# Eight instead of four output steps among the next attention's first tiles, and three instead of two heads rotated before the MLP

**Trace summary.** The page is one execution under the profiler, slowest core; times in us unless marked ns, Lnnn a source line. Parts: engine busy times, 40 slices in busy tenths (PEclk is TensorE's granted clock), DMA queues, the critical chain, the costliest instruction groups (busy, mean ns, idle before and its releaser), DMA issues.

```text
span 507.0 us, 16115 instructions
## 1 busy us (share of the span) xinstructions
PE 448.3 (88%) x6834; PEld 342.1 (67%) x6834; DVE 382.8 (76%) x744; ACT 255.9 (50%) x621; POOL 204.4 (40%) x238
## 2 busy tenths in 40 slices
PE   7788798779998999969999899979999799979996
PEld 5334455669984455859996355769996355769995
DVE  3799888989848899759756899769856899816440
ACT  1243757155555466246554566335464565527451
POOL 1264676645324455403232446604224355703221
PEclk9796889999999699999999799999999799999999
DMA  7896302345471022436280122254461111200011
GB/s 256 273 360 213 121 12 90 131 144 170 125 226 48 2 97 96 126 113 201 81 269 12 48 96 80 89 167 146 136 213 67 48 55 58 83 4 1 0 49 47
DMA packets 21656, 57.73 MB, mean 114 GB/s; under 512 B 2640, under 2 KB 6736, under 8 KB 19280
## 3 DMA queue, kind: packets, MB, share of 16 engines
q1 hardware_dynamic: 21584, 56.71, 34.3%
HBM read 42.55 MB, written 4.72 MB: 93 GB/s over the span
## 4 chain that ended last, share of the span: by engine, by line
PE 59%; DVE 26%; issue 8%; ACT 3%; DMA 2%; POOL 1%; SPq 0%; DVEq 0%; POOLq 0%; ACTq 0%
PE banks L346 12%; DVE turned L636 10%; PE banks L324 9%; DVE neg_max L605 8%; PE banks L380 7%; PE banks L381 7%; PE banks L382 7%; PE banks L362 6%; PE banks L364 5%; PE banks L363 5%; DVE conv L648 2%; DVE c_start L590 1%; DVE recip L615 1%; DVE R L585 1%; DMA w_start<-qk_swapped_dram 1%
## 5 line engine op out<-in xcount | busy, mean ns | idle before, releaser
L470 ACT ACTIVATE P<-banks,neg_max 128x576 f32<-128x576 f32 x144 | 106.6, 740 | 120.8 <-DVE neg_max L605 120.5
L751 POOL TENSOR_SCALAR P<-P,recip 128x576 f32<-128x576 f32 x144 | 105.8, 746 | 128.8 <-DVE recip L622 128.4
L324 PE MATMUL banks<-R 64*128 64x288 f32 (+1 forms) x320 | 118.7, 496 | 20.0 <-ACT P L470 17.3
L605 DVE TENSOR_REDUCE neg_max<-banks 128x1 f32<-128x576 f32 x144 | 106.4, 739 | 28.3 <-PE banks L324 28.0
L346 PE MATMUL banks<-turned,V 32*64 32x128 f32 (+1 forms) x4608 | 109.3, 303 | 17.8 <-DVE turned L636 9.7
L324 PE MATMUL banks<-RX 64*128 64x288 f32 (+1 forms) x320 | 118.8, 497 | 0.7 <-ACT P L470 0.5
L346 PEld LDWEIGHTS banks<-turned,V 32*64 32x64 f32 x4608 | 79.2, 136 | 58.1 <-issue 40.4
L755 POOL TENSOR_TENSOR u_lo<-u,u_hi 128x288 fp32r<-128x288 f32 x64 | 55.5, 871 | 153.2 <-ACT u_hi L516 153.2
L636 DVE STREAM_TRANSPOSE turned<-P 128x576 f32<-128x576 f32 x144 | 109.5, 762 | 4.1 <-POOL P L751 4.1
L648 DVE SCALAR_TENSOR_TENSOR conv<-banks,taps,conv 128x288 f32<-128x288 f32 x128 | 65.4, 513 | 47.0 <-ACT conv L505 46.9
L362 PE MATMUL banks<-x_hi,wi_hi 128*128 128x290 f32 x256 | 77.8, 304 | 11.1 <-DVE u L656 9.6
(11 more groups left out here) (36 smaller groups left out, 517.9 us busy)
## 6 DMA issues: line engine op xcount, KB each, us to landing
V<-v_rows_dram SPq DMA_DIRECT2D x16, 1152.0 KB, 6.3
RX<-R SPq DMA_DIRECT2D x64, 144.0 KB, 3.7
xc<-qk_dram SPq DMA_DIRECT2D x24, 288.0 KB, 2.9
xs<-qk_swapped_dram SPq DMA_DIRECT2D x24, 288.0 KB, 3.5
y_dram<-y_sb SPq DMA_DIRECT2D x8, 576.0 KB, 3.6
c_start<-qk_dram SPq DMA_DIRECT2D x8, 288.0 KB, 5.8
w_start<-qk_swapped_dram SPq DMA_DIRECT2D x8, 288.0 KB, 6.4
wi_raw<-w_in_dram SPq DMA_DIRECT2D x1, 2048.0 KB, 11.7
```

Of the source, the lines that this page charges most:

```text
L324: last = nc.tensor.matmul(out, x[rows, q, qc], x[rows, k, cols], start=True, stop=True)
L470: nc.scalar.activation(dst, src, ACT.Exp, bias=neg_max[:, c:c + 1], scale=1.0, accum_out=row_sum[:, c:c + 1]).then_inc(exps, 1)
L605: nc.vector.tensor_reduce(out=neg_max[:, c:c + 1], in_=banks[:, 2 * (t % 2):2 * (t % 2) + 2, 0:HALF], axis=AX.XY, op=ALU.max, negate=True) ...
L751: nc.gpsimd.tensor_scalar(p, p, recip[:, c:c + 1], 1.0, ALU.mult, ALU.mult).then_inc(normed, 1)
```

**Starting point.**

- Time, median of 3 runs: 514.37 us (513.0 to 516.76)
- The profiled execution: its time, its span: 508.85 us, 507.0 us
- Busy: PE, DVE, ACT, POOL: 88%, 76%, 50%, 40%
- Mean granted PE clock: 0.953 of full speed
- Chain that ended last, by engine: PE 59%, DVE 26%, issue 8%
- A late attention tile on DVE: maximum 0.72 to 0.76 us, transposition 0.76 us, about 1.45 us from tile to tile
- Copy of y out of PSUM on ACT (L522): 1.13 us, before tile 8's exponential in the attention
- Transfer of a head's input, issue to landing (xs): 3.5 us

**Computes.**

```python
# B=4 batches, H=8 heads, S=576, D=64; x has d_model 512; w_in 512x1024; w_out 1024x512
q, k = rotate(q), rotate(k)                       # rotary embedding of each head
p = softmax(q @ k.T / sqrt(D))                    # minus the row maximum, over (sum + 1e-9)
x = (p @ v), heads side by side                   # (B, S, 512)
h = relu(x @ w_in)
c = conv_w[0]*h[s-1] + conv_w[1]*h[s] + conv_w[2]*h[s+1]   # along the sequence, per channel
y = (h * sigmoid(c)) @ w_out
```

**Patch.** Output steps 0 to 7 now run after hidden tiles 5, 7, 8, 10, 11, 12, 13 and 14, and steps 8 to 15 among the first twelve tiles of the next attention: 8 to 11 whole, after tiles 0 to 3, and 12 to 15 in halves, after tiles 4 to 11. In the last batch steps 8 to 15 follow the last hidden tile. The ring of u has nine slots, not six. It lies in other memory, so that transposition 9 waits for the last output step, where transposition 6 did. `y_sb` has memory of its own. The copy of the first half of y moves on ACT from before unit 13 to before unit 15, and that of the second half from after tile 7 to after tile 12 (`len(LATE)`). DVE rotates three heads before the MLP (`GAP`), and five in it.

```diff
-    LAG = 5
-    UR = LAG + 1
+    UR = 9
...
-    GAP = 2
+    GAP = 3
...
-    LATE = [[(UNITS - LAG + 1, range(ND))]] + [[(n, ds)] for n in range(UNITS - LAG + 2, UNITS) for ds in (FIRST_D, LAST_D)]
+    STEPS_AFTER = [5, 7, 8, 10, 11, 12, 13, 14]
+    LATE = [[(n, range(ND))] for n in range(NF, NF + 4)]
+    LATE += [[(n, ds)] for n in range(NF + 4, UNITS) for ds in (FIRST_D, LAST_D)]
...
+        y_sb = sb("y_sb", [128, ND, HALF], F32)
...
+        sb("between", [128, 3, S], F32, mlp)
         u_hi, u_lo = sb("u_hi", [128, UR, HALF], F32R, mlp), sb("u_lo", [128, UR, HALF], F32R, mlp)
-        y_sb = sb("y_sb", [128, ND, HALF], F32, mlp)
...
                     hidden_tile(b, n, range(KD) if n >= EARLY else range(KD - 1, KD))
-                    if n >= LAG:
-                        output_step(b, n - LAG)
+                    if n in STEPS_AFTER:
+                        output_step(b, STEPS_AFTER.index(n))
                 if last:
-                    for n in range(UNITS - LAG, UNITS):
+                    for n in range(NF, UNITS):
                         output_step(b, n)
                     return
-                output_step(b, UNITS - LAG)
...
-                    if n == NF + LAG:
+                    if n == STEPS_AFTER[-1] + 1:
                         copy_y(b, 0)
...
-                if b > 0 and t == FULL + 2:
+                if b > 0 and t == TILES:
                     dve.wait_ge(y_step, b * UNITS)
-                if b > 0 and t == TILES + 3:
-                    dve.wait_ge(y_stored, 2 * b * 16)
```

**Effect.** Change in run time: +0.65%.

The changed kernel took 516.37 us, median of 20 runs (511.05 to 521.09); the kernel before took 513.05 us, median of 20 (507.06 to 516.76). The ratio is 1.0065, with a 95% interval of 1.0038 to 1.0091: 3.3 us slower (1.9 to 4.7), where 512.5 us, some 2 us less than before, was forecast. The traced execution of the changed kernel was a long one (518.2 us span) and that of the kernel before a short one (507.0 us). So the traces are read here for where time goes, and sizes are taken from the ratios.

The account below looks back on a forecast made before the run. PE binds the late MLP, DVE the tiles after the last late step. Score tile 0 4.7 us earlier, 4.0 given back; 0.5 to 1 us remain for each of three batches, 2 in all: 512.5 us, range 507.5 to 517.

Parts of the forecast that it names:

- The price of the rotation: Before the MLP: the third rotation makes x_lo start near 337.7 and not at 336.03, 1.7 us lost.
- The landing: Third rotation's input before the MLP: issued at 332.25, it lands 3.5 us on, near 335.6.
- the rotation leaving the MLP buys nothing: In the MLP: the two heads' operations that leave it gain nothing, since PE binds it.
- The gain of the moved steps: MLP and attention: four steps less ahead of score tile 0 take away 6.4 us; the attention gives back 4.0 us.
- Four steps less: MLP ahead of score tile 0: four whole output steps of 1.6 us each leave, 6.4 us less.
- given back by tile 12: Attention: 2.4 us in tiles 1 to 3, 1.1 in tiles 7 to 11, 0.5 waiting for the last gate; 4.0 us.
- The bet on the clock against the copy of y: Before the first V chunk: the copy costs some 1 us; PE busy through tile 11 keeps its clock, saving as much.
- The last batch was taken as neutral: Last batch: it does the same work, only its steps are bunched at the end.
- The warning of the forecast: Third head's input lands later among swap transfers and the y copy stalls score tile 14: 3 us a batch lost, 520 us.

**Why the forecast was wrong.**

**The main cause.** The change is 0.65% slower because the third head's rotation stands in front of x_lo on DVE (x_lo is the low part of the attention's output, for which all of the MLP waits), and waits there for its input. Alone, in the kernel before, the third rotation cost 7.6 us (ratio 1.0148, 1.0118 to 1.0179). The rest of the change alone, with two rotations, gained 4.7 us (ratio 0.9909, 0.9881 to 0.9938). Their sum is 2.9 us more, and the whole measured 3.3 us more (1.9 to 4.7). The forecast, 512.5 us, had both signs right and both sizes off by some 2.5 us, each in the kernel's favour: 5.1 us lost and 7.2 gained. So it had the sign of the sum wrong. The time lies inside its range of 507.5 to 517, near the upper end: the range was wide enough for two misses that add up, but the direction was not foreseen.

**The price of the rotation was the first term mis-sized.** The forecast let the third input land 3.5 us after its issue and x_lo start 1.7 us late, 5.1 us in three batches. 7.6 us was measured. This is the step that failed first. Over the nine such batches traced (the changed kernel twice, the third rotation alone once) x_lo started 0 to 6.0 us after x_hi was done, 3.0 on the mean. In the kernel before it started within 0.2 us. (The forecast's own numbers give 1.9 us, not 1.7: 332.25 + 3.5 + 2.2 = 337.95.) There were two faults in it.

- The landing. 3.5 us was the median over the whole kernel. This transfer is issued when the first rotation ends, with the first head's swap transfers issued right behind it and the next head's to come. In the trace that the forecast was read from it took 3.5, 4.6 and 3.3 us, and 4.7 to 4.9 in another trace of the same kernel. Over the seven traces that request it there it took 3.3 to 5.7 us, 4.4 in the middle. In the changed kernel it took 5.6, 5.1 and 4.3 us from issue to first use (99.49 to 105.07, 219.52 to 224.6, 338.88 to 343.17). So one trace, and one batch above all, was too little to read a landing from. In the last of these x_lo was 3.0 us late, and PE stood for 3.32 us where it had stood for 0.33. The Trainium skill, "DMA: Bandwidth & Descriptors", section "Latency and other measured facts", gives an average HBM access latency of 0.2 us and 2 us at high load; the traces show that the landing of one and the same transfer varies by over 2 us, but not how it divides, so that they don't show whether this is why.
- Batch 0 was priced like the others. There the second rotation ends at about 15 us after the last maximum, not 12.5, because two of DVE's operations take 2.91 and 2.73 us (2.21 and 2.90 in the first trace of the changed kernel) and not 0.76 while GpSimd subtracts the low part of w_out. The Trainium skill, "SBUF — State Buffer", section "Who interferes with whom", says that DVE and GpSimd share a pair of ports, held by one of them for a whole instruction, also where a DVE operation has two SBUF inputs and the GpSimd one reads SBUF. The trace agrees, with 2.91 against 0.75 us for one and the same operation, beside two GpSimd subtractions that took 5.71 us together. So in batch 0 a third rotation has no idle time of DVE to hide in. With the rotation alone x_lo was 3.9 us later there.

**DVE's own time is the small part.** With the steps alone, and three DVE products as long as a rotation but without a transfer in front of x_lo, the kernel took 509.26 us (ratio 0.9928, 0.9891 to 0.9964), against 0.9909 without them, or some 1 us. What costs is tied to the input. How it divides is not settled: with the third input requested beside the first two, so that DVE never waited for it, the kernel took 512.5 us (1.0016, 0.9982 to 1.0051). The changed kernel on the same chip had 1.0043 (1.0006 to 1.008), an interval that overlaps. So to request the input early brings back at most part: against the kernel with two rotations (0.9909, 0.9881 to 0.9938) it is still slower. In its one trace x_lo waited for x_hi, which PE finished later than in the seven other traces in two of three batches (16.5 and 15.7 us after the last maximum, 14.2 to 15.4 and 13.7 to 14.5 there). That three heads' transfers crowd the last V chunks fits this and is not shown: PE's pauses in V chunks, of up to 3.2 us, are found in kernels with two rotations also. With the third rotation alone, one such pause of 3.5 us, and not the rotation, made x_lo late in one of the three batches. A kernel with x_lo put ahead of the third rotation, the direct test of the order, was not run.

**That the rotation leaving the MLP buys nothing was right** (it is one head's; the forecast says two). With the third rotation alone x_lo to the last gate took 44.4 to 45.4 us, and 44.0 to 45.4 without it in two traces. PE binds that stage.

**The gain of the moved steps was the second term mis-sized.** It was to be 2.4 us a batch, 7.2 in all, and 4.7 was measured. Four steps less were to bring score tile 0 forward by 6.4 us a batch, less what x_lo is late. From x_lo to score tile 0 the trace of batch 2 shows 38.9 us for 44.3, 5.4 us. 4.0 us were to be given back by tile 12, and it was 4.4. Part of the shortfall is clock at the start of the MLP, which the forecast took as full. Where the clock stayed up there, in batch 1 of the kernel with the third input requested early, the stretch took 38.0 us, which is the 6.4 us forecast. In the 10 us after x_lo of batch 2 the clock fell in the changed kernel to a mean of 0.66 over 5 us, and it fell (0.50 to 0.68) in all four batches of both its traces. It fell in none of four batches of the one trace of the kernel before that the forecast was read from, but in two of four (0.66 to 0.73) in its second trace, and in three of four with the steps alone. It cost PE 6 matmuls of 31 in 5 us with the steps alone. In the last batch the kernel before took 54.8 us from x_lo to the end without the fall and 56.3 with it, 1.5 us more. What decides in which batch it falls is open. PE issues the same matmuls just ahead of it in either order of steps, and it fell under both. But in the last batch it fell in all five traces of the new order and in one of three of the old, so that a part of the steps' order in it is not excluded.

**The late x_lo costs clock too, in batch 0.** In the three traces with a third rotation whose input is requested after the first, the 5 us from x_lo in batch 0 were granted 0.50, the lower level of 1.2 GHz, and the next 5 us 0.51 to 0.63. PE had stood idle for x_lo before. In the five other traces these first 5 us were granted 1.00, at 2.4 GHz. The stretch from x_lo to the last gate was some 0.4 to 1.0 us longer for it. In two of these traces batch 2 had 0.66 in the first 5 us, after x_lo was late by 5.0 and 2.4 us.

**The bet on the clock against the copy of y was half right.** PE busy through tile 11 was to keep its clock, and so pay for the copy, 1 us. Over the 8.7 us from tile 12's maximum the clock was 0.80 in four batches of the changed kernel's two traces, 1.00 in one and 0.65 in one; in the kernel before it was 0.61 to 0.78. So the clock was better in five of six, though kept in one only. The copy cost more than forecast. PE waited for it some 2 us in each of three attentions, 2.08 us in this one:

```profile
410.84 1.12 ACT L523 ACTIVATE y_sb<-banks 128x1152 f32<-128x1152 f32 x1
...
412.11 0.80 PE L348 MATMUL banks<-turned,V 32*64 32x160 f32 x32 [2.08 <-ACT y_sb L523]
...
414.16 0.76 DVE L606 TENSOR_REDUCE neg_max<-banks 128x1 f32<-128x576 f32 x1 [1.81 <-PE banks L326]
```

The copy stands behind the exponential of tile 12, the first V chunk behind the copy, and score tile 14 behind the chunk, so that DVE stood for 1.81 us. From tile 12 to tile 18 it took 10.4 to 13.1 us, 11.8 on the mean, in two traces of the changed kernel, and 10.3 to 12.0, 11.1 on the mean, in two of the kernel before. So the clock did not pay for all of the copy: some 0.7 us a batch of the steps' gain may be lost here, though the ranges overlap. The same wait stands in the kernel with the steps alone, which gained 4.7 us, so it is not what made the change slower.

**The last batch was taken as neutral, and its matmuls are.** From x_lo to the end it took 56.3 us in both traces of the changed kernel and 54.8 and 56.3 in the two of the kernel before. The 1.5 us are the fall of the clock told above, which either order can have.

**The warning of the forecast** named a late landing of the third input beside a full stall at the y copy, 520 us. The landing was the right one to fear; with the gain of the steps it came to 516.4.

**What to carry to other kernels.**

Before work is moved ahead of a hand-over, look not only at how long the engine is idle there but at when that work's input can arrive: request time plus the landing of that very transfer, as a spread over batches and executions. Here it took 3.3 us in the batch that the forecast was read from and up to 5.7 elsewhere. An engine that works in order makes everything behind the wait as late as the transfer. Where a change has two parts, price and run them apart: here one part alone, the output steps with two rotations, is a kernel 0.9% faster than the one before.

**What the runs showed of the hardware that was not expected.**

- A DVE product of two 128x576 tiles took 2.90 to 2.91 us in place of 0.75 while GpSimd subtracted 128x1024 tiles, in batch 0 of all eight traces.
- One and the same 288 KB transfer took 3.3 to 5.7 us from issue to landing, over seven traces and three batches.
- PE's clock fell to a mean of 0.66 over 5 us, in some executions and not in others, after stretches alike: in the last batch of the kernel before PE had been busy for 2.80 of 5 us ahead of a stretch at 0.66 in one trace, and for 2.80 of 5 us ahead of one at 1.00 in another.
- In the V chunks PE pauses, for up to 3.5 us at a time, with no wait that the trace names, 5.5 to 9.7 us in all per execution. The cause is open.
